# Grouping fp32 key-value products in one detour, and making half operands a step later

**Trace summary.** The page is one execution under the profiler, slowest core; times in us unless marked ns, Lnnn a source line. Parts: engine busy times, 40 slices in busy tenths (PEclk is TensorE's granted clock), DMA queues, the critical chain, the costliest instruction groups (busy, mean ns, idle before and its releaser), DMA issues.

```text
span 881.8 us, 14752 instructions
## 1 busy us (share of the span) xinstructions
PE 875.5 (99%) x5372; PEld 814.0 (92%) x5372; DVE 648.0 (73%) x1256; ACT 441.4 (50%) x778; POOL 229.8 (26%) x191
## 2 busy tenths in 40 slices
PE   9999999999999999999999999999999999999998
PEld 7999999999999999999999999998998998999997
DVE  4455656788675877675777998878878878878875
ACT  5617465755332544342345755545544544554553
POOL 4644103799311389530355000000000000000000
PEclk9999999999999999999999999999999999999999
DMA  9985865442100022200033200000000000000001
GB/s 267 234 215 151 158 143 161 123 117 73 37 1 1 1 74 72 60 1 1 1 120 120 70 27 2 34 0 0 36 0 0 36 0 0 36 0 1 36 1 37
DMA packets 95598, 53.94 MB, mean 61 GB/s; under 512 B 37304, under 2 KB 86584, under 8 KB 95544
## 3 DMA queue, kind: packets, MB, share of 16 engines
q1 hardware_dynamic: 94840, 53.10, 22.4%
q10 hardware_dynamic: 704, 0.13, 0.1%
HBM read 44.96 MB, written 8.26 MB: 60 GB/s over the span
## 4 chain that ended last, share of the span: by engine, by line
PE 99%; issue 0%; DVE 0%; ACT 0%; POOL 0%; POOLq 0%; DVEq 0%
PE bank L984 24%; PE bank L986 23%; PE bank L985 23%; PE bank L1142 8%; PE bank L1141 8%; PE bank L1140 7%; PE bank L936 2%; PE bank L992 1%; PE bank L929 1%; PE bank L855 1%; PE bank L998 0%; PE bank L888 0%; PE bank L899 0%; PE bank L863 0%; PE bank L916 0%
## 5 line engine op out<-in xcount | busy, mean ns | idle before, releaser
L984 PE MATMUL bank<-x_hi,arena 128*128 128x384 f32 x554 | 187.1, 338 | 0.0
L986 PE MATMUL bank<-x_hi,arena 128*128 128x384 f32 x554 | 186.7, 337 | 0.0
L985 PE MATMUL bank<-x_lo,arena 128*128 128x384 f32 x554 | 186.0, 336 | 0.0
L984 PE MATMUL bank<-ring,slots 128*128 128x256 f32 x504 | 142.7, 283 | 0.7 <-DVE sum_b L1658 0.7
L986 PE MATMUL bank<-ring,slots 128*128 128x256 f32 x504 | 142.6, 283 | 0.0
L985 PE MATMUL bank<-ring,slots 128*128 128x256 f32 x504 | 142.6, 283 | 0.0
L1388 ACT ACTIVATE act_a<-bank 128x384 f32<-128x384 f32 x96 | 47.2, 492 | 173.8 <-PE bank L986 173.8
L1142 PE MATMUL bank<-arena,g_lo 128*128 128x512 f32 x288 | 113.1, 393 | 0.0
L1141 PE MATMUL bank<-arena,g_hi 128*128 128x512 f32 x288 | 112.9, 392 | 0.0
L1140 PE MATMUL bank<-arena,g_hi 128*128 128x512 f32 x288 | 111.9, 388 | 0.0
L984 PEld LDWEIGHTS bank<-x_hi,arena 128*128 128x128 f32 x554 | 104.4, 188 | 4.2 <-DVE x_lo L1527 0.2
(11 more groups left out here) (142 smaller groups left out, 1659.8 us busy)
## 6 DMA issues: line engine op xcount, KB each, us to landing
stage<-in_moe_w_out SPq DMA_DIRECT2D x28, 256.0 KB, 3.3
out_dram<-out_stage SPq DMA_DIRECT2D x18, 256.0 KB, 2.1
k<-in_k SPq DMA_DIRECT2D x16, 256.0 KB, 5.4
v<-in_v SPq DMA_DIRECT2D x16, 256.0 KB, 5.8
stage<-in_moe_w_in SPq DMA_DIRECT2D x16, 256.0 KB, 2.8
xy<-in_q SPq DMA_DIRECT2D x48, 72.0 KB, 3.2
stage<-in_moe_w_gate SPq DMA_DIRECT2D x12, 256.0 KB, 3.5
stage<-in_moe_w_val SPq DMA_DIRECT2D x12, 256.0 KB, 3.8
```

Of the source, the lines that this page charges most:

```text
L984: nc.tensor.matmul(ps, hi, rhs_hi, start=first, stop=False)
L985: nc.tensor.matmul(ps, hi, rhs_lo, start=False, stop=False)
L986: return nc.tensor.matmul(ps, lo, rhs_hi, start=False, stop=last)
```

**Starting point.**

- median of 3 runs: 883.21 us (883.12 to 883.23)
- the profiled execution: time, span: 883.4 us, 881.8 us
- PE / PEld busy: 875.5 (99%) / 814.0 us (92%)
- DVE / ACT / POOL busy: 648.0 (73%) / 441.4 (50%) / 229.8 us (26%)
- chain that ended last: PE 99%
- granted TensorE clock: 1.0
- plain steps with attention of batches 1 to 3: 48 to 193 us
- the first two steps of seven products: 195.18 and 202.29 us
- L1633 between step 0's split and step 1's sum_b, VectorE: at 204.81, 1.51 us

**Reference program.**

```python
B, H, S, D = 4, 8, 576, 64                     # 2304 tokens of 512
kv = np.einsum('bhsd,bhse->bhde', k, v)        # per batch and head: 64 x 64
out = np.einsum('bhsd,bhde->bhse', q, kv)
x = out / np.sqrt(np.mean(out * out, -1, keepdims=True) + 1e-6) * g_norm
x = x.transpose(0, 2, 1, 3).reshape(2304, 512)
g = x @ w_gate                                 # 512 -> 1536
x = (g / (1 + np.exp(-g)) * (x @ w_val)) @ w_out
h = x @ w_in                                   # 512 -> 2048
out = (np.maximum(h, 0) + np.log1p(np.exp(-np.abs(h)))) @ w_out2
```

**Patch.** In batches 1 to 3, pair 0 is computed behind the value products, just ahead of pair 1, and no longer behind the gate products of the same step. The first plain operand of the second make, (1, 0), is made by ScalarE at the end of step q = 0 instead of step k = 23; its two halves are made by VectorE behind steps q = 1 and q = 2 instead of behind k = 23 and q = 0. Operand (1, 1) is made in step q = 3 instead of q = 1, on both engines.

```diff
-EARLY_AT = {PLAIN - 1: (1, 0), PLAIN + 1: (1, 1), PLAIN + 7: (2, 0), PLAIN + 8: (2, 1), PLAIN + 12: (3, 0), PLAIN + 13: (3, 1),
+EARLY_AT = {PLAIN: (1, 0), PLAIN + 3: (1, 1), PLAIN + 7: (2, 0), PLAIN + 8: (2, 1), PLAIN + 12: (3, 0), PLAIN + 13: (3, 1),
             PLAIN + 25: (4, 0), PLAIN + 26: (4, 1)}
@@ attention_after_gate
                 if k == KV_AT[b]:
                     if b == 1:
                         pe.wait_ge(x_ready, NLATE0)
-                    pair(b, 0)
                 if k == KV_AT[b] + 2:
                     pair(b, 2)
                     pair(b, 3)
@@ attention_after_val
             for b in range(1, B):
                 if k == KV_AT[b]:
+                    pair(b, 0)
                     pair(b, 1)
@@ VectorE's program
             if k in FIRST_X7_AT:
                 x7_low(0, FIRST_X7_AT[k])
-            if k == PLAIN - 1:
-                x7_low_half(1, 0, 0)
         for q in range(STEPS7):
             glu7(q)
             if q in TURN_OF:
                 for i in range(2, 6):
                     x7_low(TURN_OF[q], i)
             split_g7(q)
-            if q == 0:
+            if q == 1:
+                x7_low_half(1, 0, 0)
+            elif q == 2:
                 x7_low_half(1, 0, 1).then_inc(x7_ready, 1)
-            if PLAIN + q in EARLY_AT:
+            elif PLAIN + q in EARLY_AT and q:
                 x7_low(*EARLY_AT[PLAIN + q])
```

**Predicted.** TensorE was taken to bound the kernel throughout, at 99% of the chain of waits. The sum 883.2 - 1.05 + 0.1 - 0.5 = 881.7 us led to a forecast of 881.65 us, 8 times in 10 between 880.9 and 882.6.

**After the run.** About level: a run takes 0.14% less time than it did.

| | before | after |
|---|---|---|
| median | 883.22 us (882.80 to 883.57, 22 runs) | 882.03 us (881.26 to 882.49, 22 runs) |
| the profiled execution: time, span | 883.4, 881.8 us | 882.09, 880.5 us |
| PE / DVE / ACT / POOL busy | 875.5 / 648.0 / 441.4 / 229.8 us | 873.4 / 649.4 / 440.6 / 229.2 us |

The ratio is 0.9986, 95% interval 0.9980 to 0.9993: 0.14% faster, 1.19 us by the medians, less than the 0.2% line.

What follows compares the result with a forecast made beforehand.

Steps and rivals of the forecast that it cites:

- key-value pairs: Batches 1 to 3: joining a lone pair to another saves 2 x 0.93 - 1.51 = 0.35 us per batch, 1.05 us in all.
- allowance of 0.1 us for later loads: Batches 1 to 3: the joined pair ends later, so loads into its buffers are issued later, costing 0.1 us.
- rival in which late loads cost 2 to 4 us: Batch 1: buffer freed 1.9 us later, TensorE waits at third pair or transposes, 885.1 us; slower by over 0.2%: chance 0.04.
- detour from the fp32r stream into fp32 products: Batches 1 to 3: leaving fp32r for fp32 products of 64 columns; a lone pair takes 0.93 us, two joined 1.51 us.
- wait for sum_b: Second seven-product step, sixth product: TensorE starts at 206.71 instead of 205.88; with 0.10 us restart, 0.93 us in all.
- delay from the copy of P1: Second seven-product step, fifth product: copy moves from 204.43 to 205.04 behind ScalarE's operand, giving about 0.4 us back.
- second part: Second seven-product step: removing the 0.93 us sum_b wait, less about 0.4 us for the late copy of P1, leaves 0.5 us.

**Why the prediction was nearly right, and where its sum was wrong.**

The forecast was 881.65 us, inside the 0.2% line; the median came out at 882.03 us, 0.14% faster, from 883.22. The terms of the forecast add up to 881.75 us, so 0.1 us of the 0.38 us by which it missed stands in none of its terms.

**The main cause is the key-value pairs.** A pair that stood alone now joins another, in three batches. With this part alone the kernel took 882.19 against 883.14 us, and TensorE, whose matmuls are nearly the whole chain, won 0.33 to 0.36 us at each of the three batches, 1.05 us in all, to the end of the execution. The forecast took this from two distances in the trace before (0.93 us for a lone pair, 1.51 us for two), and the traces bear it out within 0.03 us. Its allowance of 0.1 us for later loads, and its rival in which late loads cost 2 to 4 us, did not come about in the changed kernel: no wait of TensorE is recorded at the pairs. In two of the variants, the one with the half operand a step later and the one with a GpSimd subtraction left out, TensorE did lose 0.21 and 0.37 us at a tile of batch 2 behind a late load of q; whether the joined pairs or the chance of one execution made it late is not shown.

**The reason given for that saving was wrong.** The forecast called it a detour from the fp32r stream into fp32 products. With both pairs behind the gate products instead, fp32 tile products of 128 rows stood alone in the fp32r stream and started 0.17 us behind it, the usual distance, while tile products of 64 rows started 0.27 us behind it; with the way back, the same eight products took 1.24 and 1.57 us of the stream, and TensorE won 0.35 us in the batch with the former and nothing in the batch with the latter. The cost, 0.35 us for leaving and coming back, belongs to the other shape in the array (128*64 against 128*128). The numbers of the sum were unharmed, since every pair has the 128*64 shape. This is the row of the trace after, the weight loads at the entry to a pair:

```profile
61.64 0.19 PEld L986 LDWEIGHTS bank<-x_hi,arena 128*128 128x128 f32 x1
62.08 0.55 PEld L929 LDWEIGHTS bank<-v,k 128*64 128x64 f32 x16 [0.25 <-issue]
```

The loads stand still for 0.25 us, and the profile shows nothing that they wait for. The Trainium skill, TensorEngine Tiling (Array Packing), section Key Properties, says that a change of the tiling mode drains TensorE, and by that the cost would hang on the shape and not on the data type. The traces agree, with 0.27 against 0.17 us for two fp32 products of different shape; a drain itself is not visible in them.

**The wait for sum_b went, as forecast.** The half operand that stood ahead of sum_b in the second seven-product step left it, and with it the 0.93 us that TensorE had lost there.

**The delay from the copy of P1 was mis-sized.** ScalarE's operand now stands ahead of the copy of P1, and TensorE stops at the fifth product for it, as forecast, but for 0.18 and not 0.4 us. The copy was expected 0.61 us later relative to TensorE and came 0.40 us later (at 203.57 in a kernel that is 1.26 us ahead, so 204.83 on the old scale, against 204.43), because ScalarE's whole row of work began 0.2 us earlier relative to TensorE. With that operand made a step earlier again, the stop was gone and the 0.93 us came in full.

**Two losses were not foreseen, and they took what was left of the second part.** In the fourth seven-product step (q = 3) TensorE loses 0.49 us to a new wait for sum_b, and in the last one 0.30 us. So the second part gave 0.93 - 0.18 + 0.09 - 0.49 - 0.30 = 0.05 us in the profiled execution, against 0.5 us in the forecast (by itself, without the pairs, 0.35 us by the trace, as nothing was lost in the last step). The step of the forecast that failed is the silent assumption that a half operand moved to another step takes its 0.4 to 0.5 us there. It took 1.53 us, as it had at its old place (1.51 us), because it again fell beside a GpSimd subtraction. The 1.51 us stood in the table ahead of the forecast, which did not ask why it was three times the 0.44 us of an undisturbed one. The first half, moved behind q = 1, took 0.97 us, and it too ended 0.29 us behind a GpSimd operation.

Two runs show this to be the cause of the wait in q = 3. With the half one step later, where GpSimd is idle, it took 0.48 us, the wait was gone and the kernel took 881.65 us. With the half at its place and GpSimd's one subtraction replaced by a fill that reads nothing, it took 0.48 us, the wait was gone and the kernel took 881.45 us. A third, with the operands moved but the pairs as before, had the wait with the same 1.53 us, so it does not come from the pairs. The old wait of 0.93 us was most likely of the same kind: in the kernel before, the half started at 204.81 inside a pair of GpSimd subtractions; no run took those away.

The Trainium skill, SBUF — State Buffer, section Who interferes with whom, says that a VectorE instruction with two SBUF inputs and a GpSimd instruction that reads SBUF exclude each other, and that the order of issue decides which one blocks. The traces agree in the main: the half, which has two SBUF inputs, ended 0.29 us behind the end of the GpSimd operation that had begun first, which is less than the 0.44 us that it takes undisturbed, so a part of it was not held back; and in the last step of the kernel with ScalarE's operand early, where the two began together, VectorE took 0.56 and GpSimd 1.72 us, where in the changed kernel VectorE began 0.02 us later and took 1.70 us to GpSimd's 1.30.

**The loss in the last step has the same look.** In the step before it, VectorE multiplies twice (L1679 and L1682). The stretch from the start of the first to the end of the second took 1.67 us before, 1.63 us with the pairs alone, 1.72 us with the operands alone and 1.73 us with the one subtraction left out, and these lose at most 0.04 us in the last step. It took 1.96 us in the changed kernel, 1.89 us with the half a step later and 1.88 us with both pairs behind the gate products, and these lose 0.30, 0.21 and 0.20 us. So TensorE is late by about what VectorE lost there beside GpSimd. The one exception, the kernel with ScalarE's operand early (2.02 us, and nothing lost), is the one in which VectorE's next subtraction came first and took 0.56 us. This is read from the traces; no run took GpSimd's operation away at that place.

What stays open is what sets the starts of VectorE and GpSimd there, which decide by a few hundredths of a microsecond: which of the weights' loads and copies does it was not tried.

**What to carry to other kernels.**

Where TensorE is the whole chain, price an interleaved product from start to start (last normal product before to second normal product after), with one and with two members in the excursion: the difference is the cost of leaving and coming back, and grouping the members saves it each time. Group them by shape in the array: that, and not the data type, set the cost here. Before moving a VectorE operation with two SBUF inputs, compare its duration at its place with the shortest of its kind; if it is far longer, see which GpSimd operation runs beside it, and move it to a step in which GpSimd is idle, not just to a later one.

**What the runs showed of the hardware that was not expected.**

An fp32 product of the usual 128*128 shape entered the fp32r stream at the usual 0.17 us, while one of 128*64 shape entered at 0.27 us, and eight of them with the way in and out took 1.24 against 1.57 us. VectorE's operations of 0.44 and 0.56 us took 1.5 and 1.7 us beside a GpSimd subtraction that began up to 0.6 us before them, and a difference of 0.02 us in the starts decided which of the two engines paid.
